# Regrouping the top-1 routing to 6, 6, 6, 4 and 2 tiles, and turning the first tile of k unscaled, in a fused attention and mixture-of-experts kernel

### What does this kernel compute?

```python
def _attn_ref(r, k, v, w, u):                  # 4 x 8 heads x 768 steps x 48
    ...
    for t in range(S):
        cur = np.einsum('bhd,bhe->bhde', u[None] * kt, vt)
        y[:, :, t] = np.einsum('bhd,bhde->bhe', rt, state + cur)
        state = w[None, :, :, None] * state + np.einsum('bhd,bhe->bhde', kt, vt)

def _moe_ref(x, w_skip, w_gate, w1, w2):       # x 3072 x 384, 8 experts, F = 1024
    do_compute = x @ w_skip > 0
    xc = x[do_compute]
    logits = xc @ w_gate
    e_idx = np.argmax(logits, axis=1)
    probs = softmax(logits)                    # gate_w = probs of the chosen expert
    for e in range(E):
        h = np.maximum(xc[mask] @ w1[e], 0.0)
        y[mask] = gate_w[mask, None] * (h @ w2[e])
    out[do_compute] = xc + y

def _moe2_ref(x, phi, w1, w2):                 # 32 slots, 4 for each of 8 experts
    logits = x @ phi
    slot_input = softmax(logits, axis=0).T @ x
    slot_out[e] = np.maximum(slot_input[e] @ w1[e], 0.0) @ w2[e]
    return softmax(logits, axis=1) @ slot_out
```

### What does the change do?

The groups become 6, 6, 6, 4 and 2 tiles, with tables of the steps at which ranks are taken and scatters issued. The choice, one-hot and rank of the fourth group move behind the loop, the third group's one-hot and count move up within a step, and the count of rows and the overflow test move behind the positions. The gate of the last pair but one moves into the last step. For tile 0, ScalarE copies k unscaled to the padded tile, TensorE turns it at once, and VectorE multiplies it by the turned decay table as it leaves PSUM; GpSimd scales the padded tile only afterwards. ScalarE instead of VectorE copies the decay table wk out of PSUM, and VectorE builds the powers for r after the product for k. The rows of the first expert are turned to three banks and split into high and low part in thirds, with a semaphore for each third. The warming products are fewer.

```diff
@@ -64,11 +64,12 @@
     XG_CUTS = (0, 1, 3, E)
-    WARM = 8
+    WARM = 5
     BLANK = 2
     PIECES = 3
-    GROUPS = ((0, 6), (6, 12), (12, 16), (16, 20), (20, 24))
-    RANKED = 4
+    GROUPS = ((0, 6), (6, 12), (12, 18), (18, 22), (22, 24))
+    RANKED = (10, 16, 21)
+    SCATTERED = (12, 18, 23)
     STORES = ((0, 1), *((t, t + 2) for t in range(1, NT - 1, 2)), (NT - 1, NT))
@@ -392,7 +393,7 @@
-        p_tot = p_yT[:, 0:E]
+        p_tot = bank[0][:, 0:E]
         IN_LOOP = 3
@@ -480,6 +485,10 @@
             return bank[6][0:(P, T1B)[j], j * P:(j + 1) * P]
+
+        def p_first(kk):
+
+            return bank[(0, 1, 6)[kk]][:, 0:T1]
@@ -631,6 +640,7 @@
             pool.wait_ge(wk_ready, 1)
+            pool.wait_ge(kT_mm, 1)
             scale_k(0)
@@ -656,13 +666,13 @@
                     for i in range((hi - lo + 1) // 2):
-                        if t == hi + 6 + i:
+                        if t == SCATTERED[q] + i:
                             pool.wait_ge(blank_st, 16 * (E * T1 // P // BLANK))
...
             for q, (lo, hi) in enumerate(GROUPS):
-                left = [x for x in range(lo, hi) if q >= IN_LOOP or hi + 6 + (x - lo) // 2 >= NT]
+                left = [x for x in range(lo, hi) if q >= IN_LOOP or SCATTERED[q] + (x - lo) // 2 >= NT]
                 if left:
@@ -757,8 +767,13 @@
             nc.scalar.activation(act_first[:, :], wT[:, :], ACT.Copy)
+            act.wait_ge(consts_ready, 1)
+            act.wait_ge(rk_in[0], 48)
+            nc.scalar.activation(turned(kt[0][:, :, :])[:, :, :, 0:D], straight(kin[0][:, :, :]), ACT.Copy).then_inc(kt_ready, 1)
+            act.wait_ge(qT_mm, 1)
+            nc.scalar.activation(straight(wk[:, :, :]), turned(bank[2][:, :].rearrange("p (h c) -> p h c", c=HS)),
+                                 ACT.Copy).then_inc(wk_ready, 1)
             act.wait_ge(pads_ready, 2)
-            copy_bT(0)
             for t in range(NT):
@@ -766,6 +781,9 @@
                     copy_xT(t - 2)
+                if t == NT - 1:
+                    copy_pair(LAST - 1)
+                    copy_pair_back(LAST - 1)
                 if group_of(t, 3) is not None:
@@ -775,20 +793,24 @@
                     copy_pair((t - 3) // 2)
-                if group_of(t, RANKED) is not None:
-                    copy_ranks(group_of(t, RANKED))
+                if ranked_at(t) is not None:
+                    copy_ranks(ranked_at(t))
                 if t in W1_AT:
                     w1_high(0, W1_AT.index(t))
+            exp_gates(IN_LOOP)
             copy_xT(NT - 2)
             copy_xT(NT - 1)
-            copy_pair(LAST - 1)
             copy_pair(LAST)
-            copy_pair_back(LAST - 1)
             copy_pair_back(LAST)
...
             def rows_high(e):
-                act.wait_ge(xgT_mm, e + 1)
+                if e == 0:
+                    for kk in range(KD):
+                        act.wait_ge(xgT_mm, kk + 1)
+                        high(xgTp[HI][:, kk, :], p_first(kk), xg_hi)
+                    return
+                act.wait_ge(xgT_mm, KD + e)
                 high(xgTp[HI][:, 0:2, :], bank[0][:, 0:2 * T1].rearrange("p (k t) -> p k t", t=T1), xg_hi)
@@ -950,11 +972,12 @@
             last.then_inc(tables_ready, 1)
+            dve.wait_ge(tables_ready, 1)
+            dve.wait_ge(kT_mm, 1)
+            V.tensor_tensor(bT[0], p_kT[:, :].rearrange("p (n c) -> p n c", c=C), qw[:, :, :], ALU.mult).then_inc(bT_ready, 1)
             for i in range(7):
...
                 link(V.tensor_tensor(pw[:, :, n:2 * n], pw[:, :, 0:n], power(i).unsqueeze(2).to_broadcast([P, NP, n]), ALU.mult))
-            dve.wait_ge(qT_mm, 1)
-            V.tensor_copy(straight(wk[:, :, :]), turned(bank[2][:, :].rearrange("p (h c) -> p h c", c=HS))).then_inc(wk_ready, 1)
             link(V.tensor_tensor(w128[:, :], power(6), power(6), ALU.mult))
@@ -1001,16 +1024,18 @@
                 lo, hi = GROUPS[q]
-                n, side = hi - lo, q % 2
+                n = hi - lo
                 V.tensor_tensor(oh_r[:, 0:n, :], io("rev").unsqueeze(1).to_broadcast([P, n, E]), g_first[:, 0:n].unsqueeze(2).to_broadcast([P, n, E]),
...
                     V.tensor_copy(oh_own[:, 0:n, :], oh[:, 0:n, :])
+                link(V.tensor_scalar(ebase[:, lo:hi], g_first[:, 0:n], -float(T1), E * T1 + BIG, ALU.mult, ALU.add))
+
+            def count(q):
+                n, side = GROUPS[q][1] - GROUPS[q][0], q % 2
                 link(V.tensor_reduce(g_add, oh[:, 0:n, :].rearrange("p c e -> p e c"), AX, ALU.add))
                 V.tensor_tensor(tot[1 - side][:, :], tot[side][:, :], g_add, ALU.add).then_inc(cum_ready, 1)
-
-                link(V.tensor_scalar(ebase[:, lo:hi], g_first[:, 0:n], -float(T1), E * T1 + BIG, ALU.mult, ALU.add))
@@ -1062,14 +1087,13 @@
                     scale_r(t + 1)
-                if t == NT - 2:
-                    choose(IN_LOOP)
                 if t % NC + 1 < NC:
...
                     add_own(t - 1)
-                if t == NT - 1:
-                    one_hot(IN_LOOP)
+                if t == GROUPS[IN_LOOP - 1][1] + 3:
+                    one_hot(IN_LOOP - 1)
+                    count(IN_LOOP - 1)
                 dve.wait_ge(rku_ready, 2 * t + 2)
@@ -1083,13 +1107,21 @@
                     link(V.tensor_copy(xt[:, :, IC], io("tok")))
-                for piece, step in ((choose, 2), (one_hot, 3), (weigh, 4), (place, 5), (spill, 5), (mask, 7)):
+                for piece, step in ((choose, 2), (one_hot, 3), (count, 3), (weigh, 4), (place, 5), (spill, 5), (mask, 7)):
                     q = group_of(t, step)
-                    if q is not None and q < IN_LOOP and (q, piece) != (IN_LOOP - 1, mask):
+                    if q is not None and (q < IN_LOOP - 1 or q == IN_LOOP - 1 and piece is choose):
                         piece(q)
+                if t == GROUPS[IN_LOOP - 1][1] + 3:
+                    weigh(IN_LOOP - 1)
+                if t == GROUPS[IN_LOOP - 1][1] + 4:
+                    place(IN_LOOP - 1)
+                    spill(IN_LOOP - 1)
+            choose(IN_LOOP)
+            one_hot(IN_LOOP)
             add_own(NT - 1)
...
             place(IN_LOOP)
+            count(IN_LOOP)
             mask(IN_LOOP - 1)
@@ -1099,21 +1131,23 @@
             spill(IN_LOOP + 1)
-
-            dve.wait_ge(total_mm, 1)
-            link(V.tensor_reduce(most[:, :], p_tot, AX, ALU.max))
-            V.tensor_single_scalar(ov_flag[:, :], most[:, :], float(T1), ALU.is_gt).then_inc(flag_ready, 1)
             mask(IN_LOOP + 1)
...
             for i in range(2):
+                if i == 1:
+                    count(IN_LOOP + 1)
                 dve.wait_ge(lmT_mm, i + 1)
...
             V.tensor_scalar(ssb[:, 0:P], ident[:, :], M["0"][:, 0:1], None, ALU.mult).then_inc(m0_ready, 1)
+
+            dve.wait_ge(total_mm, 1)
+            link(V.tensor_reduce(most[:, :], p_tot, AX, ALU.max))
+            V.tensor_single_scalar(ov_flag[:, :], most[:, :], float(T1), ALU.is_gt).then_inc(flag_ready, 1)
@@ -1173,9 +1207,14 @@
             def rows_low(e):
-                dve.wait_ge(xg_hi, 2 * e + 1)
+                if e == 0:
+                    for kk in range(KD):
+                        dve.wait_ge(xg_hi, kk + 1)
+                        low(xgTp[LO][:, kk, :], p_first(kk), xgTp[HI][:, kk, :]).then_inc(xg_lo, 1)
+                    return
+                dve.wait_ge(xg_hi, KD + 2 * e - 1)
                 low(xgTp[LO][:, 0:2, :], bank[0][:, 0:2 * T1].rearrange("p (k t) -> p k t", t=T1), xgTp[HI][:, 0:2, :])
-                dve.wait_ge(xg_hi, 2 * e + 2)
+                dve.wait_ge(xg_hi, KD + 2 * e)
                 low(xgTp[LO][:, 2, :], bank[1][:, 0:T1], xgTp[HI][:, 2, :]).then_inc(xg_lo, 1)
@@ -1310,11 +1349,6 @@
-            warm_up(WARM)
-            pe.wait_ge(tables_ready, 1)
-            for n in range(NP):
-                last = T.transpose(bank[2][:, n * P:(n + 1) * P], qw[:, n, :], ident[:, :])
-            last.then_inc(qT_mm, 1)
@@ -1328,7 +1362,7 @@
             def transpose_k(t):
-                pe.wait_ge(kt_ready, t + 1)
+                pe.wait_ge(kt_ready, t + 2 if t else 1)
                 if t >= 4:
@@ -1393,11 +1427,19 @@
+            warm_up(WARM)
             transpose_r(0)
-            warm_up(WARM)
             transpose_k(0)
+            pe.wait_ge(tables_ready, 1)
+            for n in range(NP):
+                last = T.transpose(bank[2][:, n * P:(n + 1) * P], qw[:, n, :], ident[:, :])
+            last.then_inc(qT_mm, 1)
+            warm_up(4)
+            pe.wait_ge(wk_ready, 1)
             for t in range(NT):
                 c = t % NC
+                if t == NT - 1:
+                    x_T(t - 2)
                 pe.wait_ge(aT_ready, t + 1)
@@ -1406,20 +1448,27 @@
                             last.then_inc(A_mm, 1)
+                if ranked_at(t - 1) is not None:
+                    pe.wait_ge(rk_ready, ranked_at(t - 1) + 1)
                 if t >= 4 and t % 2 == 0:
                     pair_T((t - 4) // 2)
```

(40 more changed lines are left out.)

### Where does the old version spend its time?

How to read it: one execution, slowest core, us unless ns; L and a number is a source line. 1 busy time by engine, 2 the same in 40 slices (tenths; PEclk the granted TensorE clock), 3 DMA queues, 4 the chain that set the end, 5 groups by cost and what they waited for, 6 DMA issues and landing times.

```text
span 367.6 us, 9486 instructions
## 1 busy us (share of the span) xinstructions
PE 340.2 (93%) x3863; PEld 292.0 (79%) x3863; DVE 230.6 (63%) x518; ACT 159.9 (43%) x349; POOL 116.2 (32%) x139
## 2 busy tenths in 40 slices
PE   5899999999999998788999999999999999899970
PEld 5688888888888786648999999999999998654350
DVE  6686678677877877846575757575767571414170
ACT  1255455445544663215555555555555551111160
POOL 2786454578847944620001010101010101200000
PEclk9999999999999999789999999999999999999995
DMA  7799998999655611149999595454527469999458
GB/s 132 143 218 289 240 282 212 226 220 252 139 110 118 146 33 37 58 120 324 395 341 316 199 317 207 140 204 147 203 96 244 132 204 356 395 393 390 171 207 308
DMA packets 109644, 79.61 MB, mean 217 GB/s; under 512 B 78894, under 2 KB 102719, under 8 KB 109600
## 3 DMA queue, kind: packets, MB, share of 16 engines
q1 hardware_dynamic: 103744, 72.62, 65.6%
q10 hardware_dynamic: 3808, 3.67, 3.5%
q0 software_dynamic: 2048, 2.70, 2.1%
HBM read 68.15 MB, written 13.51 MB: 222 GB/s over the span
## 4 chain that ended last, share of the span: by engine, by line
PE 76%; DMA 8%; DVE 7%; issue 4%; POOL 2%; ACT 0%; SPq 0%; DVEq 0%; POOLq 0%; ACTq 0%
PE bank L1601 18%; PE bank L1642 18%; PE bank L1405 7%; PE bank L1433 6%; DMA home<-in_moe_w_dram 5%; PE bank L1440 3%; PE bank L1426 3%; PE bank L1335 3%; PE bank L1345 2%; PE bank L1367 2%; PE bank L1326 2%; DVE am L1061 2%; PE bank L1356 2%; PE bank L1540 2%; DVE home L1300 2%
## 5 line engine op out<-in xcount | busy, mean ns | idle before, releaser
L676 POOL DMA_INDIRECT slot_logits<-Lg,idu x16 | 15.3, 956 | 145.4 <-DVE Lg L1189 143.0
L1601 PE MATMUL bank<-xgTp_low,w1p_high 128*128 128x224 f32 x192 | 53.8, 280 | 1.6 <-issue 1.6
L1642 PE MATMUL bank<-hTp_high,w2p_low 128*128 128x224 f32 x192 | 53.3, 278 | 0.0
L1642 PE MATMUL bank<-hTp_low,w2p_high 128*128 128x224 f32 x192 | 52.7, 274 | 0.0
L1601 PE MATMUL bank<-xgTp_high,w1p_low 128*128 128x224 f32 x192 | 52.7, 274 | 0.0
L1601 PE MATMUL bank<-xgTp_high,w1p_high 128*128 128x224 f32 x192 | 52.6, 274 | 0.0
L1642 PE MATMUL bank<-hTp_high,w2p_high 128*128 128x224 f32 x192 | 52.5, 273 | 0.0
L1168 DVE TENSOR_TENSOR w2p_low<-w2s,w2p_high 128x1536 fp32r<-128x1536 f32 x16 | 28.1, 1754 | 32.2 <-ACT w2p_high L737 32.2
L1061 DVE TENSOR_TENSOR am<-bank,upper 128x512 f32<-128x512 f32 x48 | 30.9, 686 | 22.9 <-PE bank L1405 22.8
L1601 PEld LDWEIGHTS bank<-xgTp_low,w1p_high 128*128 128x128 f32 x192 | 36.8, 192 | 1.8 <-issue 1.8
L1642 PEld LDWEIGHTS bank<-hTp_high,w2p_low 128*128 128x128 f32 x192 | 36.9, 192 | 0.6 <-issue 0.6
(11 more groups left out here) (226 smaller groups left out, 697.9 us busy)
## 6 DMA issues: line engine op xcount, KB each, us to landing
w1s<-in_moe_w_dram SPq DMA_DIRECT2D x8, 1536.0 KB, 6.7
w2s<-in_moe_w_dram SPq DMA_DIRECT2D x8, 1536.0 KB, 6.9
home<-in_moe_w_dram SPq DMA_DIRECT2D x5, 1536.0 KB, 15.0
rin<-in_r_dram SPq DMA_DIRECT2D x48, 96.0 KB, 3.6
kin<-in_k_dram SPq DMA_DIRECT2D x24, 192.0 KB, 4.2
vin<-in_v_dram SPq DMA_DIRECT2D x24, 192.0 KB, 3.7
out_dram<-home SPq DMA_DIRECT2D x11, 384.0 KB, 4.6
w1s<-in_moe_w_dram SPq DMA_DIRECT2D x6, 512.0 KB, 5.0
```

Of the source, the lines that this page charges most:

```text
L676: g.indirect_dma_start(out=l_d, out_offset=bass.IndirectOffsetOnAxis(ap=idu[e % 2][j][0:n, :], axis=0), in_=Lg[0:n, j, e, :], in_offset=No ...
L1601: last = T.matmul(bank[2 + f // 2][:, (f % 2) * T1:(f % 2 + 1) * T1], w1p[part_w][:, kk, f * P:(f + 1) * P], xgTp[part_x][:, kk, :], start ...
L1642: last = T.matmul(out_y, w2p[part_w][:, f, kk * P:(kk + 1) * P], hTp[part_h][:, f, :], start=(f == 0 and i == 0), stop=(f == NF - 1 and i ...
```

### How long did it take before?

| | |
|---|---|
| median of 3 runs | 372.48 us (369.34 to 372.92) |
| the profiled execution's own time | 369.42 us |
| its span in the profile | 367.6 us |
| TensorE busy | 340.2 us (93%) |
| VectorE busy | 230.6 us (63%) |
| ScalarE busy | 159.9 us (43%) |
| GpSimd busy | 116.2 us (32%) |

### What was predicted before the run?

TensorE is busy nearly throughout, but does not set the time at the start and the passage, where GpSimd's scatters do. Savings of 0.5 + 1.9 + 0.9, about 3.3 us, gave 369.2 us, range 366.0 to 372.0.

### Faster or slower?

New time over old: 1.0071, so slower.

The changed kernel took 373.91 us (median of 20 runs, 371.62 to 375.54), the kernel before, on the same chips, 370.98 us (20 runs, 368.97 to 372.92): ratio 1.0071, 95% interval 1.0051 to 1.0092. It became slower, by about 2.9 us. The profiled execution of the changed kernel took 373.9 us; that of the kernel before took 369.42 us, so the two traces differ by more (4.6 us of span) than the medians.

The account below looks back on a forecast made before the run.

Parts of the forecast that it names:

- the start of the attention: Up to the first masked product: dropping k's scaling chain, with the powers for r built later, saves 0.5 us.
- the passage to the experts: From attention to experts, where GpSimd's scatters were said to set the time: 1.9 us and 0.9 us saved.
- transposes of the gathered rows: At the passage, on TensorE: start near 162.2 us in place of 164.07, 1.9 us saved.
- the rows in thirds: First expert's rows split in thirds: about 0.9 us off 0.81 us of transposes and the 1.64 us wait behind.
- the slot sums: Sums of the unrouted rows, holding TensorE from 158.78 to 162.87 us: their chain moves earlier by perhaps 0.7 us only.
- The maximum: Part of the slot sums' chain (masks, maximum, exponential) at the passage, said to move by perhaps 0.7 us.
- The last scatter: On GpSimd at the passage: starts near 154.5 to 155 us in place of 157.80, some 3 us earlier.
- The way to the other side: Longer scatter queue and fuller steps 21 to 23 delay last positions: 374 us; slower by over 1% had chance 0.06.

### Why was the prediction wrong?

Forecast was 369.2 us, 3.3 us less than the first measured median: 0.5 us from the start of the attention, 1.9 and 0.9 from the passage to the experts. Measured is 373.9 us, 2.9 us more than the kernel before took beside it. The passage did about what was said; the start lost 7.0 us in the traces, and its step is the one that failed.

**The start.** The prediction saw that the powers for r, "1.84 us on VectorE", would move behind the product for k, and put them down at their old length. They had been that short because GpSimd was idle in that stretch. Behind the product for k they run beside GpSimd's scaling: the seven steps took 3.19 us, the small step behind them 0.84 in place of 0.15, and the first masked product started at 15.01 us in place of 12.82. Delayed so, the copies of the constants at the end of the first tile met GpSimd too, 2.90 us in place of 0.88. TensorE paused for 3.05 and 2.41 us, and behind each pause its granted clock fell to 0.50. By the fourth tile 7.0 us were lost. This is the main cause, shown by one edit: with the powers built ahead of the product for k, and nothing else changed, the kernel took 366.8 us where the changed one takes 373.9 and the kernel before, beside it, 371.3. That it is the meeting with GpSimd and not the order alone that stretches the powers, a second edit shows: with GpSimd held back until VectorE had built the powers and scaled r, in the changed order, they took 1.83 us and the kernel 369.7 us. With the constants alone copied early it took 370.8 us.

The Trainium skill, in "SBUF — State Buffer", section "Who interferes with whom", says that a VectorE instruction with two SBUF inputs contends with a GpSimd instruction that reads SBUF, that copies and casts may contend as well, in a mode in which the engine that issues first holds the shared ports for its whole instruction, and that a reduction does not contend on this chip. The traces agree: the two-input powers went from 1.84 to 3.19 us and the copies from 0.88 to 2.90 us, while beside a GpSimd product the reduction of r times k took 0.55 us (kernel before, at 16.05 us) and the multiplication of r from PSUM 0.69 us, as long as alone.

**Also in the start:** the gain of 0.5 us was not there either. With GpSimd held back and the powers at their old length, the first masked product started at 13.04 us, 0.2 us later than in the kernel before. With the powers first, it started 0.8 us earlier, but the third one 0.12 us later.

**The passage.** Said were 2.8 us: transposes of the gathered rows 1.9 us earlier, and 0.9 us from the rows in thirds. With the old start and the new passage alone, the first expert product came 2.3 us earlier (164.2 in place of 166.5 us), and the kernel took 367.3 us, ratio 0.990. That the sum came near is in part luck, since its two terms missed in opposite directions. The thirds gave more: 1.2 us, from 2.44 to 1.26 us behind the start of the transposes. The transposes gave less: 1.1 us. Their wait of 1.20 us for the gather is gone, but the slot sums, which they now follow at once, ended no earlier than before: they started only 0.2 us earlier, where 0.7 was said, and took 4.38 us in place of 4.09, at a granted clock that was still 0.50 in their first half microsecond.

The maximum did come 0.7 us earlier (scaled at 154.88 us in place of 155.56), but the subtraction on VectorE behind it began 0.17 us later (157.34 in place of 157.17), and with it the exponential. That the sums still began 0.2 us earlier is due to something the prediction left out: in the kernel before they waited last for the ten warming products ahead of them on TensorE, until 158.78 us, and not for the exponential, whose first half was done by 158.28. In the new order the overflow test stands between the maximum and the subtraction; the load of its flag and the branch on it, which stood there before too, must now follow it. The test ended at 155.55 us and the product that spreads the maximum at 156.44, and VectorE shows no work until 157.34; that the load and the branch fill this time is argued from the order and was not tried alone.

The last scatter started 2.2 us earlier, where 3 was said: twelve queue without a break, not ten, as the two that the last step issues start only at 141.44 us, straight ahead of the ten behind the loop.

**The way to the other side** named in the prediction, the longer queue of scatters and the fuller steps 21 to 23, did not come: with the old start put back, the same queue and the same steps stand in a kernel that is 1.0% faster than the one before. That the time came out near the 374 us named for it is luck: it got there by another way, through the start.

### What carries over to other kernels?

A duration from a profile holds for what ran beside it. Before a VectorE step with operands in SBUF is moved, look at what GpSimd does at the place where it will stand, and move it to a stretch where VectorE waits and GpSimd is idle. A small delay can push later steps under another engine's work: follow the delay through the next tiles, until the distance to the old trace no longer grows.

### What did the runs show of the hardware that had not been expected?

- A VectorE step on 128 x 4 elements of two SBUF operands took 0.84 us beside a GpSimd product of 1.17 us, and 0.15 us alone. With GpSimd beginning 0.43 us behind the first of the seven steps in place of 0.85, they took 4.70 us in place of 3.19. GpSimd lost far less: its first two products took 2.06 us beside the powers, and 1.96 in the kernel before.
- With eight warming calls at the start in place of five, TensorE's transposes were at 0.60 us each four by 8.29 us, yet behind a pause of 3.1 us the next 16 products took 2.08 us, where 1.16 is usual.
- The granted clock of the records does not tell all: from 7 to 10 us it reads 1.00 in the changed kernel, while four transposes took 1.06 us, as long as at 17.23 us, where it reads 0.50, and 0.60 to 0.66 later.
